# Block 0 of a fused attention, MLP and expert kernel: products of the low half of v on their own, other single slices, an earlier table read

## What was changed

In block 0 the new `values_rows` takes the place of `values` for every head but the first: high and low half of v get matmuls of their own, of 64 columns each, that add up in the same 64 PSUM partitions. ScalarE then copies the sum alone (`x_alone`) and VectorE's `x_add` is left out in this block. The two steps with a single slice move from slices 2 and 3 to slices 6 and 11. SyncE reads expert 0's table entry before it waits for the first pad row, not after it.

```diff
--- before.py
+++ after.py
@@ -90,7 +90,7 @@
 def hidden_steps(first):
 
     if first:
-        return [(0, 1), (2,), (3,)] + [(j, j + 1) for j in range(4, NJ, 2)]
+        return [(0, 1), (2, 3), (4, 5), (6,), (7, 8), (9, 10), (11,), (12, 13), (14, 15)]
     return [(j, j + 1) for j in range(0, NJ, 2)]
 
 
@@ -487,6 +487,7 @@
 
             sp.wait_ge(table_ready, 1)
             pad(sp, 0, pad_first)
+            n, first = expert_table(sp, 0)
             sp.wait_ge(pad_first, 16)
             sp.wait_ge(row_out, 16 * QB * NB)
 
@@ -494,7 +495,6 @@
                 sp.wait_ge(xg_free, first + i + 1)
                 sp.dma_start(xg[:, :], rows_dram[bass.ds(e * REGION + i * P, P), :]).then_inc(xg_in, 16)
 
-            n, first = expert_table(sp, 0)
             with sp.Fori(0, n) as i:
                 sp.wait_ge(xg_free, first + i + 1)
                 sp.dma_start(xg[:, :], rows_dram[bass.ds((i + EARLY) * P, P), :]).then_inc(xg_in, 16)
@@ -763,6 +763,22 @@
                                        pt[b][:, :, :, :].rearrange("p q s c -> p (q s c)")[:, p0:p0 + c1 - c0],
                                        start=b == 0 and kb == (1 if first else 0), stop=b == 1 and kb == KB - 1,
                                        skip_group_check=True)
+                mm.then_inc(pv_done, 1)
+
+            def values_rows(n, first, dst=tb):
+
+                pe.wait_ge(v_lo, n - H)
+                k0 = 1 if first else 0
+                for b, halves in ((0, (0, 1)), (1, (0,))):
+                    pe.wait_ge(pt_cut, 2 * n + b + 1)
+                    for kb in range(k0, KB):
+                        c0, c1 = max(0, kb - 1) * P, min(QB, kb + 1) * P
+                        p0 = P * max(0, 2 * kb - 1)
+                        for half in halves:
+                            mm = pe.matmul(dst[0:D, c0:c1], vhl[:, kb, half, :],
+                                           pt[b][:, :, :, :].rearrange("p q s c -> p (q s c)")[:, p0:p0 + c1 - c0],
+                                           start=b == 0 and kb == k0 and half == 0, stop=b == 1 and kb == KB - 1,
+                                           skip_group_check=True)
                 mm.then_inc(pv_done, 1)
 
             def transpose_sinks(dst):
@@ -929,6 +945,8 @@
                         sink_values(t + 1, 2 * ends, up[0])
                     if n == H:
                         values_head(n, tb)
+                    elif att and lead == 0:
+                        values_rows(n, first)
                     elif att:
                         values(n, first)
                     if ends in (0, 1):
@@ -1109,10 +1127,11 @@
                 act.wait_ge(pv_done, 2 * c + 2)
                 nc.scalar.activation(xsum[:, c, :], sbk[:, 0:BT], ACT.Copy).then_inc(x_sum, 2)
 
-            def x_even(n, src=tb):
+            def x_alone(n, h, src=tb):
 
                 act.wait_ge(pv_done, n + 1)
-                nc.scalar.activation(xsum[0:D, 0, :], src[0:D, 0:BT], ACT.Copy).then_inc(x_sum, 1)
+                rows = slice(D * (h % 2), D * (h % 2) + D)
+                nc.scalar.activation(xsum[rows, h // 2, :], src[0:D, 0:BT], ACT.Copy).then_inc(x_sum, 1)
 
             def x_lower(n, h, src=tb):
 
@@ -1243,8 +1262,8 @@
                     if att:
                         if u % H == 0:
                             act.wait_ge(x_lo, KC * (t + ends) + 1 if ends == 1 else 1)
-                        if n == H:
-                            x_even(n)
+                        if lead == 0:
+                            x_alone(n, u % H)
                         else:
                             x_lower(n, u % H)
                     if ends in (0, 1):
@@ -1396,7 +1415,7 @@
                                   ALU.subtract).then_inc(pt_lo, 1)
 
             def x_add(n, h, src=tb):
-                dve.wait_ge(x_part, n - H)
+                dve.wait_ge(x_part, n - 2 * H)
                 rows = slice(D * (h % 2), D * (h % 2) + D)
                 dve.tensor_tensor(xsum[rows, h // 2, :], src[0:D, 0:BT], xsum[rows, h // 2, :], ALU.add).then_inc(x_sum, 1)
 
@@ -1624,7 +1643,7 @@
                         finish_rows(t - 1)
                     if att and u == 2:
                         split_vs(t + 1)
-                    if att and n != H:
+                    if att and lead:
                         x_add(n, u % H)
                     if ends in (0, 1):
                         x_whole(t + 1, 2 * ends + 1, up[1])
```

## The computation

```python
def _attn_ref(q, k, v, n_sink, window):          # q, k, v: (4, 8, 768, 64)
    ...
    keep = is_sink | in_window
    scores = np.where(keep, scores, -1000000000.0)
    ...
    return np.matmul(a, v).astype(np.float32)

def _moe_ref(x, w_in, w_out):                     # (3072, 512), (512, 2048), (2048, 512)
    h = np.maximum(x @ w_in, 0.0)
    return (h * h @ w_out).astype(np.float32)

def _moe2_ref(x, w_gate, w_output_gate, w1, w2):  # 8 experts, 512 -> 1024 -> 512
    ...
    for e in range(E):
        mask = e_idx == e
        ...
        h = np.maximum(x[mask] @ w1[e], 0.0)
        ye = h @ w2[e]
        out[mask] = gate_w[mask, None] * eom[mask, e, None] * ye
```

## Where the time went without the edit

| | before |
|---|---|
| median of three runs | 1102.84 us (1100.49 to 1104.69) |
| the profiled execution's own time | 1100.15 us |
| its span in the profile | 1098.7 us |
| mean granted TensorE clock | 0.998 |
| TensorE (PE) busy | 1077.3 us, 98% |
| weight loads (PEld) | 934.6 us, 85% |
| VectorE (DVE) | 688.2 us, 63% |
| ScalarE (ACT) | 546.3 us, 50% |
| GpSimd (POOL) | 284.4 us, 26% |
| TensorE's share of the chain that ended last | 91% |

### Its profile

How to read it: one execution, slowest core, us unless ns; L and a number is a source line. 1 busy time by engine, 2 the same in 40 slices (tenths; PEclk the granted TensorE clock), 3 DMA queues, 4 the chain that set the end, 5 groups by cost and what they waited for, 6 DMA issues and landing times.

```text
span 1098.7 us, 18093 instructions
## 1 busy us (share of the span) xinstructions
PE 1077.3 (98%) x5820; PEld 934.6 (85%) x5821; DVE 688.2 (63%) x1608; ACT 546.3 (50%) x1304; POOL 284.4 (26%) x448
## 2 busy tenths in 40 slices
PE   7989999999999999999999999999999999999998
PEld 5879899999989889989989989987788887788886
DVE  5788877876877876787786763655646222834222
ACT  5667664655564665465556443443645222733222
POOL 4623232423332332242333230104122000310010
PEclk9999999999999999999999999999999999999999
DMA  8434212221312131222131104325765111821110
GB/s 207 127 127 156 71 49 67 83 66 45 92 56 65 55 95 45 75 73 66 45 104 44 50 30 172 113 70 204 259 229 191 47 39 41 287 85 39 48 36 32
DMA packets 43914, 103.94 MB, mean 95 GB/s; under 512 B 10303, under 2 KB 17343, under 8 KB 43841
## 3 DMA queue, kind: packets, MB, share of 16 engines
q1 hardware_dynamic: 29184, 52.38, 16.3%
q0 software_dynamic: 11632, 39.62, 9.9%
q10 hardware_dynamic: 3024, 11.01, 3.2%
HBM read 87.75 MB, written 16.29 MB: 95 GB/s over the span
## 4 chain that ended last, share of the span: by engine, by line
PE 91%; DVE 5%; ACT 1%; DMA 1%; issue 1%; SPq 0%; POOL 0%; DVEq 0%; ACTq 0%; POOLq 0%
PE triple L791 23%; PE triple L805 23%; PE triple L1006 14%; PE triple L983 13%; PE double L715 3%; PE triple L762 3%; PE double L993 2%; PE triple L750 2%; PE double L820 2%; PE triple L727 1%; PE triple L961 1%; PE triple L993 1%; PE double L813 1%; DVE wset L1327 1%; PE double L741 1%
## 5 line engine op out<-in xcount | busy, mean ns | idle before, releaser
L791 PE MATMUL triple<-xthi,wset 128*128 128x384 f32 x1024 | 289.5, 342 | 0.7 <-DVE xtlo L1415 0.5
L805 PE MATMUL triple<-wset,h2hi 128*128 128x512 f32 x768 | 249.0, 406 | 0.0
L791 PEld LDWEIGHTS triple<-xthi,wset 128*128 128x128 f32 x1024 | 188.2, 188 | 6.0 <-DVE xtlo L1415 3.3
L1006 PE MATMUL triple<-wset,eht 128*128 128x512 f32 x672 | 175.0, 402 | 0.0
L791 PE MATMUL triple<-xtlo,wset 128*128 128x384 f32 x512 | 173.2, 338 | 0.0
L983 PE MATMUL triple<-wset,ext 128*128 128x512 f32 x672 | 166.6, 397 | 0.0
L805 PEld LDWEIGHTS triple<-wset,h2hi 128*128 128x128 f32 x768 | 137.7, 190 | 22.9
L1134 ACT ACTIVATE r<-triple 128x384 f32<-128x384 f32 x128 | 62.3, 486 | 183.9 <-PE triple L791 183.7
L805 PE MATMUL triple<-wset,h2lo 128*128 128x512 f32 x384 | 152.2, 396 | 0.0
L983 PEld LDWEIGHTS triple<-wset,ext 128*128 128x128 f32 x672 | 124.1, 188 | 25.6
L1006 PEld LDWEIGHTS triple<-wset,eht 128*128 128x128 f32 x672 | 122.0, 189 | 25.3 <-issue 0.5
(11 more groups left out here) (194 smaller groups left out, 1628.6 us busy)
## 6 DMA issues: line engine op xcount, KB each, us to landing
raw_qk<-qk SPq DMA_DIRECT2D x55, 454.0 KB, 3.3
stage<-w_exp POOLq DMA_DIRECT2D x48, 512.0 KB, 5.6
xg<-expert_rows SPq DMA_DIRECT2D x29, 257.0 KB, 2.7
raw_v<-v SPq DMA_DIRECT2D x55, 128.0 KB, 2.3
mlp_stage<-w_mlp ACTq DMA_DIRECT2D x13, 512.0 KB, 4.0
stage<-w_exp SPq DMA_DIRECT2D x8, 512.0 KB, 6.6
stage<-w_exp ACTq DMA_DIRECT2D x8, 512.0 KB, 3.7
raw_vs<-vs SPq DMA_DIRECT2D x8, 256.0 KB, 3.0
```

The costliest lines, as they stand in the source:

```text
L791: mm = pe.matmul(up[j % 2][:, 0:BT], w_in[:, a, j // 2, c, P * (j % 2):P * (j % 2) + P], xt[par][b][:, c, :], start=c == 0 and (a, b) == P ...
L805: mm = pe.matmul(acc[q][:, :], h2[a][:, j % 2, P * q:P * q + P], w_out[:, b, j, :], start=j == 0 and (a, b) == PASSES[0], stop=j == NJ - 1 ...
L1006: mm = pe.matmul(yps[:, :], eht[a][:, P * c:P * c + P], w2[par][:, b, c, :], start=c == 0 and (a, b) == PASSES[0], stop=c == FC - 1 and (a ...
```

## On the chip

The kernel needs nearly the same time, 0.24% more.

The changed kernel took 1104.46 us, median of 14 runs (1100.79 to 1110.26), the kernel before 1102.59 us beside it (14 runs): a ratio of 1.0024, 95% interval 1.0013 to 1.0035, so 2.6 us slower (1.4 to 3.9). The profiled execution took 1104.03 us.

The account below looks back on a forecast made before the run. The prediction took TensorE, 98% busy, to bound the kernel. About +3 us for block 0 and -1.4 us for the earlier table read gave about +1.5 us, or 1104.3 us, range 1099 to 1109.

Parts of the forecast that it names:

- main mechanism: Block 0: single slices still cost waits for VectorE after their move, 2.21 us for kl in the step after.
- +3 us for block 0: Block 0: added matmuls and waits, less the waits there now and part of the additions, about 3 us longer.
- part of the additions: Block 0: VectorE loses eight additions of 0.55 us; part of that was subtracted, with no size given.
- -1.4 us for the earlier table read: Turn to the experts: reading during the pad store takes most of TensorE's 1.46 us wait for rows off, -1.4 us.
- matmul term: Block 0, products of v: 31 more matmuls in eight heads, +3.0 us on TensorE.
- its own waits, 7.9 us in all: Block 0: 2.21 us for kl behind each of two singles, 1 us added, 0.7 and 1.8 us for w_out pieces.
- 0.7 and 1.8 us of wait: Doubled early steps (2, 3) and (4, 5): TensorE waits for w_out pieces split in that same step.
- added 1 us: Single-slice steps of block 0: both now carry two weight pieces, where the first had one, 1 us more.
- where TensorE is full, that buys nothing: Block 0: VectorE's eight saved additions of 0.55 us gain no time in steps where TensorE is full.
- the forecast's price: Products of v in block 0: 0.096 us per matmul, from eight matmuls taking 0.77 us.

## Afterwards

### Why the prediction was right, and which of its terms were not

The forecast was 1104.3 us, 1.5 us slower, within 0.5%; measured were 1104.46 us and 2.6 us (1.4 to 3.9). Its main mechanism was right: the single slices cost waits for VectorE at their new places, more than at the old ones. Its sum came out partly by luck. It took +3 us for block 0 (31 more matmuls, longer waits for VectorE, less the waits there before and a part of the additions that VectorE is spared) and -1.4 us for the earlier table read. It gave block 0 "about 3 us", as much as its matmul term alone. But its own waits, 7.9 us in all, exceed those of the trace before (0.70, 0.20, 0.62, 0.52, 2.21 and 0.32 us, 4.6 in all) by another 3.3 us, so the terms named add up to 6.3; it then took the 3.3 off again for "part of the additions", for which it had no number. The waits came as forecast, 7.8 us in the trace (0.75, 1.88, 2.46, 2.18 and twice 0.28). The matmuls and the additions spared, taken together, cost nothing that could be measured: one term was 3 us too dear and the other was never priced, and the two errors cancelled.

**The main cause.** The new places of the single slices make the kernel slower. With everything else of the change kept and the slices put back, the kernel took 1099.82 us, 4.2 us less than the changed one (about 2.3 to 6.1) and 1.5 us less than the one before; moved alone, they cost 2.0 us (0.7 to 3.4). The two intervals overlap, so 2.0 and 4.2 need not be two different costs. The mechanism is VectorE's queue in block 0. A step hands VectorE the scores, and ScalarE's exponentials come between; only then do the weight pieces and the split of k follow, in that order. Two things hang on their end:

- `mlp_down` of slices 2 and 4, drawn a step ahead by the doubling, needs pieces split in that same step. The forecast gave 0.7 and 1.8 us of wait; the trace shows 0.75 and 1.88.
- behind a single slice TensorE arrives at the next scores before kl, the low half of q and k, is there. The forecast kept the 2.21 us of before for each of the two singles and added 1 us, since both now stand in steps with two pieces, where the first had had one: 5.4 us together. Measured were 2.46 and 2.18 us, against 0.62 and 2.21 before.

That the pieces set these waits was shown by splitting the same pieces in other steps, two in each of the first two steps and one in the third and in the single one: the waits of 0.75 and 1.88 us went, the wait behind the first single slice fell to 1.05 us, that behind the second, whose pieces had stayed, kept its 2.18 us, block 0 shrank by 3.6 us, and the kernel took 1098.37 us, 6.1 us less than the changed one (about 4.2 to 8.0).

**The step that failed: "+3.0 us" for 31 matmuls, and "where TensorE is full, that buys nothing" of the additions spared.** With the products alone changed, the time was the same, -0.3 us (-1.9 to +1.2), and block 0 was 0.8 us shorter in the trace. The price per matmul was read from a full step and multiplied by all eight heads. But in a step whose end is a wait for VectorE, matmuls ahead of the wait are free: without the 31 low products the first four steps of the changed kernel's block 0 stayed the same within 0.03 us, the waits before the ends of three of them being about 0.35 us longer, and the kernel took 0.9996 of the time (uncertain by 2 us). In a full step, one that ends without such a wait, the four matmuls cost 0.34 us, near the 0.38 of the forecast's price: the price was right, the number of steps that pay it was not. In the kernel before, VectorE's addition was on TensorE's path too: behind five of the eight heads the next head's transposes waited for it, 0.10 to 0.24 us in a full step by the distance between starts, 0.32 us behind a single slice. That wait stands among those of the weight loads (1.4 us in all), and only the last one among those of the matmuls; the forecast went by the latter alone. The largest part is in the last step of block 0: there the weight loads before waited 0.5 us for the low part of the input, which VectorE takes behind its additions, and 0.5 us for ScalarE's exponentials; with the products changed they wait for neither, and the step falls from 11.47 to 10.71 us. That the second of these waits too goes back to the addition is not shown.

**The table read: -1.4 us forecast.** The forecast took the wait of 1.46 us of one trace as the worth of the earlier read. The mechanism held: the rows are asked for about 1 us sooner behind the pad store (3.1 to 3.7 us behind it in all five traces with the earlier read, 4.4 to 4.7 us in the three without), and the wait is gone. But the size did not: two other kernels with the read in its old place waited 0.67 and 0.80 us, and not 1.46. And in the changed kernel 0.98 us come back in the next two tiles, where TensorE waits 0.36 and 0.24 us for the low part of the hidden values; every kernel with the earlier read shows such a wait, 0.57 to 1.11 us in all up to the fifth tile, and none without it. Between the first and the fifth tile of rows the changed kernel takes 55.30 us, the kernel before 55.94, and those two others, with the old read, 55.27 and 55.28; the four traces with the earlier read and no fall of TensorE's clock there take 55.06 to 55.61. So in the traces the earlier read is worth 0.9 us at most, and in some pairs nothing. VectorE had meanwhile waited 5.20 us for the store of an earlier tile's result, against 1.86 us before; I take that for the reason, but did not test it, and with the products alone changed VectorE waited 3.11 and 3.70 us there without a wait of TensorE's behind it. With the read alone the kernel took 1.1 us less (from 2.3 less to 0.2 more), so its worth stays open.

**The clock.** The forecast left it out. In the trace before, TensorE's granted clock falls from 2.4 to 1.2 GHz for about 3.5 us, after three waits of 0.62, 0.52 and 2.21 us within about 10 us; the step takes 12.12 us where its like takes 10.4 to 10.6, so 1.6 us are lost. The changed kernel's trace has no fall in block 0, which hides 1.6 us of what the new places cost when the two traces are compared. Over the runs, none of 35 of the kernel before has a mean granted clock above 0.998, while 10 of 12 with the places alone moved have 0.999 or 1.000, and their median is no lower (1102.7 us against 1101.8). So in most runs the new places lose less by the clock and are not the faster for it. It is not so in all: 6 of the 14 runs of the changed kernel have 0.996 or 0.997 and a median of 1107.2 us, the 8 others (0.999 or 1.000) 1103.4 us, which is 0.8 us above the kernel before. Much of the measured 2.6 us thus comes with those six runs. Where the clock fell in them was not seen, and why only some runs have it stays open.

### What to carry to other kernels

A matmul added to a step costs its issue time only if the step ends on TensorE: sort the steps by what ends them before multiplying a price by their number, and look at the waits of the weight loads too, since an operand that comes late can show there alone. When slices of work are moved between steps, the producers' schedule (here, which weight pieces are split in which step) has to move with them; here that was worth more than the whole change. A wait read from one trace is one draw: the 1.46 us for the rows were 0.67 and 0.80 us in two other traces of the same code there, and what its removal is worth has to be read some tiles further on.

### What the runs showed of the hardware that was not expected

The two profiles differ most, by 2.83 us, in the code that is the same in both. TensorE's timeline before, the scores of two heads in the opening stretch:

```profile
16.77 2.52 PE L727 MATMUL triple<-raw_qk 64*128 64x132 f32 x6
...
22.29 1.47 PE L727 MATMUL triple<-raw_qk 64*128 64x132 f32 x6
```

and after:

```profile
22.41 2.53 PE L727 MATMUL triple<-raw_qk 64*128 64x132 f32 x6
...
27.94 1.54 PE L727 MATMUL triple<-raw_qk 64*128 64x132 f32 x6
```

The same six matmuls take 2.5 us at first and 1.4 to 1.5 us later, and the later pace begins some 5.5 us later in one run than in the other, though both kernels had done the same until 22 us, 0.12 to 0.13 us apart. The granted clock in the windows reads 1.00 from the start in both, so it does not show this stretch. The Trainium skill ("TensorE: Matmul & The Clock Gate", part 1) states that TensorE begins at 1.2 GHz, that activity releases it to 2.4 GHz, and that the moment varies from run to run; the trace agrees in that the first matmuls are the slow ones, by a ratio of 1.6 to 1.7 in these lines, and in the variation. That the slow pace here is that clock is not shown, as the granted clock reads 1.00. So 2.83 us of the 3.8 us between the two profiles say nothing of the change: stretches have to be compared from a common landmark.
